# Second perceptron: the matmuls of the sixth and seventh product of a pair interleaved

### What does this kernel compute?

```python
def _moe2_ref(x, w_in, w_out) -> np.ndarray:
    h = x @ w_in
    beta = 1.0
    neg = h <= -beta
    pos = h >= beta
    g = np.where(pos, h, np.where(neg, 0.0, (h + beta) ** 2 / (4.0 * beta)))
    return (g @ w_out).astype(np.float32)
```

### What does the change do?

From the second pair on, products 6 and 7 are issued together: the waits and the two wide matmuls of product 6, the waits and the two wide matmuls of product 7, then the two narrow ones of product 6 and the two narrow ones of product 7. Each product still signals `product_ready` after its last narrow matmul. All other products, and the first pair, keep their order. The function `product` is split in two: the waits (`begin_product`) and the matmuls of one weight part (`product_of`).

```diff
+TOGETHER = ((0,), (1,), (2,), (3,), (4,), (5, 6))
...
-            def product(t, i, par, p):
+            def begin_product(t, i, p):
 
                 n = pair_number(t, i)
-                of_w, of_x, bank, begins = PRODUCTS[p]
+                of_x = PRODUCTS[p][1]
...
-                for w in (HI, LO):
-                    for j in range(2):
...
-                last.then_inc(product_ready, 1)
+
+            def product_of(t, i, par, p, w):
+
+                of_w, of_x, bank, begins = PRODUCTS[p]
+                for j in range(2):
...
+                    if w == HI:
+                        nc.tensor.matmul(banks[:, bank, :].rearrange("p (x n) -> p x n", x=2), weights, moving,
+                                         start=(begins and j == 0), stop=False, skip_group_check=True)
+                    else:
+                        last = nc.tensor.matmul(banks[:, bank, HALF:], weights, moving[:, HI, :], start=False,
+                                                stop=(j == 1), skip_group_check=True)
+                if w == LO:
+                    last.then_inc(product_ready, 1)
...
-                    for p in range(NP):
-                        product(t, i, par, p)
-                        for _ in range((EARLIER_BLOCKS if n > 0 else EARLIER_BLOCKS_AT_FIRST).get(p + 1, 0)):
+                    for together in TOGETHER if n > 0 else ((p,) for p in range(NP)):
+                        for p in together:
+                            begin_product(t, i, p)
+                            product_of(t, i, par, p, HI)
+                        for p in together:
+                            product_of(t, i, par, p, LO)
+                        for _ in range((EARLIER_BLOCKS if n > 0 else EARLIER_BLOCKS_AT_FIRST).get(together[-1] + 1, 0)):
                             down_block(*earlier(n), next(blocks))
```

More of the change, by code:

```diff
@@ L694, in product @@
-                last.then_inc(product_ready, 1)
+            def product_of(t, i, par, p, w):
+                of_w, of_x, bank, begins = PRODUCTS[p]
+                for j in range(2):
+                    if of_x[0] == "sum":
+                        moving = x_sum_split(of_x[1])[:, :, j, :]
+                    else:
+                        k, n_half = of_x[1:]
+                        moving = x_t[:, par, :, 2 * k + j, n_half * HALF:(n_half + 1) * HALF]
+                    if of_w[0] == "sum":
+                        weights = w_sums_in(i % 2)[:, j, w, of_w[1] * P:(of_w[1] + 1) * P]
+                    else:
+                        f = i + of_w[1] * SLICE_PAIRS
+                        weights = w_in[:, 2 * of_w[2] + j, w, f * P:(f + 1) * P]
+                    if w == HI:
+                        nc.tensor.matmul(banks[:, bank, :].rearrange("p (x n) -> p x n", x=2), weights, moving,
+                                         start=(begins and j == 0), stop=False, skip_group_check=True)
+                    else:
+                        last = nc.tensor.matmul(banks[:, bank, HALF:], weights, moving[:, HI, :], start=False,
+                                                stop=(j == 1), skip_group_check=True)
+                if w == LO:
+                    last.then_inc(product_ready, 1)
```

### What did one profiled run look like?

How to read it: one execution, slowest core, us unless ns; L and a number is a source line. 1 busy time by engine, 2 the same in 40 slices (tenths; PEclk the granted TensorE clock), 3 DMA queues, 4 the chain that set the end, 5 groups by cost and what they waited for, 6 DMA issues and landing times.

```text
span 1597.7 us, 26226 instructions
## 1 busy us (share of the span) xinstructions
PE 1585.9 (99%) x9582; PEld 1323.9 (83%) x9582; DVE 1090.6 (68%) x2044; ACT 762.4 (48%) x1722; POOL 249.3 (16%) x322
## 2 busy tenths in 40 slices
PE   8999999999999999999999999999999999999999
PEld 6888888888888888888887888888888888888887
DVE  5778776666767776663146777777777777777765
ACT  5564444444344444433455454545454545555543
POOL 5644031120404010000342000000000000000000
PEclk9999999999999999999999999999999999999999
DMA  9534132221313221200335353434353433444341
GB/s 195 142 87 119 34 113 53 71 83 44 119 24 106 54 80 34 67 15 16 130 96 181 106 159 102 144 98 158 106 158 106 133 119 120 131 132 132 106 132 54
DMA packets 174508, 162.11 MB, mean 101 GB/s; under 512 B 117280, under 2 KB 123424, under 8 KB 172080
## 3 DMA queue, kind: packets, MB, share of 16 engines
q0 software_dynamic: 44448, 96.54, 20.4%
q1 hardware_dynamic: 127280, 63.26, 14.3%
q10 hardware_dynamic: 2656, 0.66, 0.2%
HBM read 133.17 MB, written 27.26 MB: 100 GB/s over the span
## 4 chain that ended last, share of the span: by engine, by line
PE 98%; DVE 1%; DMA 0%; issue 0%; ACT 0%; POOL 0%; DVEq 0%; POOLq 0%
PE banks L709 25%; PE banks L705 25%; PE banks L635 24%; PE banks L689 14%; PE banks L692 7%; PE banks L805 1%; PE banks L817 1%; DMA w_in_split<-w_in_sums_split 0%; PE banks L763 0%; PE banks L646 0%; PE banks L793 0%; DVE prob_sum L1310 0%; DVE score_max L1284 0%; POOL w_out_split L505 0%; DVE prob_sum_inverse L1336 0%
## 5 line engine op out<-in xcount | busy, mean ns | idle before, releaser
L709 PE MATMUL banks<-w_out_split,hidden_split 128*128 128x512 f32 x1728 | 441.6, 391 | 1.1 <-DVE stage L1261 1.1
L705 PE MATMUL banks<-hidden_split,w_out_split 128*128 128x512 f32 x1728 | 418.4, 391 | 0.0
L635 PE MATMUL banks<-x_t_split,w_in_split 128*128 128x512 f32 x1716 | 409.2, 389 | 0.0
L705 PEld LDWEIGHTS banks<-hidden_split,w_out_split 128*128 128x128 f32 x1728 | 322.5, 188 | 67.5 <-issue 0.3
L635 PEld LDWEIGHTS banks<-x_t_split,w_in_split 128*128 128x128 f32 x1716 | 322.0, 188 | 66.7
L709 PEld LDWEIGHTS banks<-w_out_split,hidden_split 128*128 128x128 f32 x1728 | 303.8, 188 | 49.8 <-DVE stage L1261 1.5
L1060 ACT ACTIVATE banks<-banks 128x512 f32<-128x512 f32 x144 | 84.6, 587 | 378.1 <-PE banks L635 376.4
L1382 DVE TENSOR_TENSOR hidden_split<-banks,hidden_split 128x512 fp32r<-128x512 f32 x144 | 99.6, 692 | 210.8 <-ACT banks L1065 209.7
L1133 ACT COPY hidden_in_parts<-banks 128x512 f32<-128x512 f32 x288 | 169.0, 587 | 138.8 <-PE banks L692 137.3
L689 PE MATMUL banks<-x_t_split,w_in_split 128*128 128x512 f32 x720 | 225.4, 394 | 1.9 <-DMA w_in_split<-w_in_sums_split 1.9
L1457 DVE TENSOR_TENSOR hidden_in_parts<-banks,hidden_in_parts 128x512 f32<-128x512 f32 x216 | 149.4, 692 | 81.2 <-ACT hidden_in_parts L1133 57.0
(11 more groups left out here) (101 smaller groups left out, 1348.6 us busy)
## 6 DMA issues: line engine op xcount, KB each, us to landing
w_in_split<-w_in_sums_split POOLq DMA_DIRECT2D x72, 1024.0 KB, 5.5
mlp_out_t<-stage SPq DMA_DIRECT2D x9, 1024.0 KB, 3.9
v_and_probs_t<-mlp_out_t SPq DMA_DIRECT2D x9, 1024.0 KB, 4.8
shared<-in_q_dram SPq DMA_DIRECT2D x68, 128.0 KB, 3.0
shared<-in_k_dram SPq DMA_DIRECT2D x68, 128.0 KB, 3.2
v_and_probs_t<-in_v_dram SPq DMA_DIRECT2D x66, 128.0 KB, 3.3
w_in_sums_split<-stage POOLq DMA_DIRECT2D x16, 512.0 KB, 3.0
out_dram<-stage SPq DMA_DIRECT2D x8, 1024.0 KB, 6.5
```

What stands on the lines that cost most here:

```text
L635: last = nc.tensor.matmul(h_ps[:, bank, :], w_in[:, kt, w, cols], x_t[:, par, x, kt, :], start=(kt == 0 and w == HI and x == HI), stop=(kt ...
L705: last = nc.tensor.matmul(acc[:, j, :], w_out[:, of_w, w, cols], hid[:, half, x, :], start=first, stop=end)
L709: last = nc.tensor.matmul(acc[:, j, :], hid[:, half, w, cols], w_out[:, of_w, x, :], start=first, stop=end)
```

### How long did it take before?

| what | value |
|---|---|
| time, median of 3 (lowest to highest) | 1601.95 us (1599.52 to 1603.6) |
| profiled execution: time, span | 1599.54 us, 1597.7 us |
| PE busy share | 99% |
| PE share of the chain that ended last | 98% |
| granted TensorE clock, mean of the run | 1.00 |
| PE busy in the stretch 1200 to 1400 us | 200.00 of 200 us |
| DVE, ACT, POOL busy in that stretch | 148.34, 99.70, 14.82 us |
| idle time of PE before L689 in the whole run | 1.9 us, ended by a DMA |

### What was predicted before the run?

PE was taken to bound the kernel in the second perceptron. Pitch at 0 to 0.01 us per pair (under 0.7 us in all) and a wait at no cost gave no change, 1601.5 us, range 1598.5 to 1605.0.

### Did it help?

The kernel needs nearly the same time, 0.14% more.

The changed kernel takes 1603.51 us (median of 22 runs, 1601.27 to 1606.28), the kernel before 1601.03 us beside it (22 runs, 1599.34 to 1605.18). The ratio is 1.0014, with a 95% interval of 1.0008 to 1.0020: slower by a little, and clear of the measurement's uncertainty. The profiled execution has a span of 1600.4 us against 1597.7 us before.

What follows compares the result with a forecast made beforehand.

Steps and rivals of the forecast that it cites:

- slower by over 0.3%: Case of the whole kernel's time rising by more than 0.3%; chance 0.09, against 0.87 for within 0.3%.
- The bound: In the second perceptron PE is busy throughout and nothing else is near the end, so PE sets the time.
- The pitch: PE's matmuls of products 6 and 7, reordered: 0 to 0.01 us per pair, under 0.7 us in all.
- The wait: Product 7's wait for DVE's addition freeing bank 6: over 0.14 us after the addition, expected to just fit, no cost.
- The rest: ACT's copy after product 6, the addition after product 7 and the next weight-sum load come later; none reaches PE.
- 1609 us: Strongest opposing case: the addition's signal comes too late for product 7's early load, PE stalls 0.1 us in 71 pairs.

### Why was the prediction wrong on the direction?

The forecast was no change, 1601.5 us, and slower by over 0.3% was held unlikely. The time did stay within 0.3% and inside the range of 1598.5 to 1605.0 us, but it moved: 1603.51 us against 1601.03, ratio 1.0014 with an interval of 1.0008 to 1.0020. The main cause of the outcome is that the new order lengthens the distances between PE's matmuls, with no idle time of PE in the steady pairs: 10366.7 ns per pair of hidden slices in place of 10333.3, in each of the 64 steady pairs looked at. Over 71 pairs these 33.3 ns are 2.37 us of the 2.48 us. Two things make them up. One is a weight load that the wait for DVE's addition now holds back by 17 ns (20.0 of the 33.3 ns go when the wait is taken away); the other is that four narrow matmuls (256 columns) stand in a row (13.3 ns).

**The bound was right.** PE sets the time of the second perceptron. The 33.3 ns per pair came out in the time: 2.37 us by the trace, 2.48 us by the medians.

**The pitch was read wrongly.** The prediction said that the reordering costs or gives 0 to 0.01 us per pair, since narrow matmuls already ran at about 0.117 us and no seam seemed to cost much. That term is too small: four narrow ones in a row cost 13.3 ns more than two and two, 0.94 us over 71 pairs. With that alone, and the wait where it was, a pair took 10346.7 ns; with the changed order and the wait taken away it took 10346.7 ns as well, against 10333.3 before. The 0.117 us was itself a mean of an undisturbed 113.3 ns and a disturbed 119.2 ns. And the second wide pair, read as about 0.46 us, is 1211.18 - 1210.71 = 0.47 us in the timeline, where two undisturbed wide matmuls take 0.453 us: the seam was there to be seen, in the wide matmuls behind the narrow ones.

**The wait was the step that failed.** The prediction allowed the wait for DVE's addition until 0.12 us before product 7's matmul, because one load was seen that close to its matmul with nothing held up, and concluded that it would just fit, at no cost. That bound holds for plain waiting: the profile of the changed kernel shows PE idle nowhere in these pairs, and when the wait was asked for one wide matmul earlier still, so that the load started 246 ns behind the matmul ahead, a pair lost 133.3 ns, of which such a bound explains about 129. What failed is that a wait inside the bound was put at nothing. A load here normally starts 3 ns behind the start of the matmul ahead, 0.22 us before its own, and the release came 17 ns too late for that (the load started 20.0 ns behind, in every steady pair). That alone costs: with the matmuls in the old order and only the wait asked for at that earlier point, a pair took 10350.1 ns, 16.8 more than before (13 in most pairs, 27 in a quarter of them). The two terms come to 30.1 of 33.3 ns; taking the wait away from the changed kernel gave back 20.0 ns, 1.42 us over 71 pairs, so the late load costs about 3 ns more there. It isn't a price of every late load: with one narrow matmul per product, eight pairs had a load of product 5 that started 17 to 21 ns behind, and they took no longer than the others. Why it costs in one place and not in the other stays open.

**The rest was right.** ACT's copy after product 6 did come about half a microsecond later and DVE's addition after product 7 was later still (they start at 1212.85 and 1213.08 us in the pair shown); the next pair's first matmul at 1215.63 us waited for neither. And 1609 us was a fair price for a stall of 0.1 us per pair: the kernel with the wait one wide matmul earlier still, which loses 0.133 us per pair, took 1610.7 us in its one run beside 1599.94. It was only not this kernel.

What stays open is what in the chip the disturbance is. The kernel before loses 33.3 ns in each of four places of a pair, around one product or two, whether two narrow matmuls stand there or four with wide ones between, and the lengthened distances run on over two to five matmuls behind the last narrow one (six in the changed kernel). It isn't adjacency of narrow ones (with one alone per product a pair lost 141.3 ns over the undisturbed sum, against 133.3), nor a lack of slack in the weight loads (with 288 columns in place of 256 no load was late and 200 ns or more per pair were lost).

### What carries over to other kernels?

In a kernel that PE fills to 99%, a wait that is over before its matmul is due isn't yet free: compare the release with the start of the matmul ahead, where the weight load would start, not with the start of the matmul that waits. Where it comes later, measure the round, for such a load cost 13 to 27 ns in one place here and nothing in another. Don't break long even runs of matmuls of one width more often than needed, and don't expect that sorting narrow and wide ones mends it: all four other orders tried here (four narrow together, alternating, narrow first, wide together then narrow) took longer per pair in the trace than plain wide, wide, narrow, narrow. For effects of tens of nanoseconds per round, take the distance of equal points of a round from the trace; it repeats to 1 ns in the steady rounds here, where the whole time scatters by 5 us and more.

### What did the hardware show that was not expected?

- At the full granted clock (1.00, the level of 2.4 GHz) a wide matmul of 512 columns starts every 226.7 ns and a narrow one of 256 every 113.3 ns when undisturbed: in proportion, with 17/16 of a clock period per column. With 264 columns the first narrow one took 120.4 to 121.1 ns, over the proportion (116.9), with 288 it took 127.9 to 128.6 (127.5). The Trainium skill, page "TensorE: Matmul & The Clock Gate", section "Back-to-back issue gap", gives N / 2.4 + 2.5 ns for a single matmul by itself, which would be 215.8 and 109.2 ns, and about 131 ns for 512 columns in a stream of loads and matmuls; the trace of this stream disagrees with both, and the measurement decides.
- One weight load that started 18.2 ns behind the matmul ahead in place of 3.3, with more than 200 ns left to its own matmul, lengthened a pair by 16.8 ns in the mean (a wait asked for two narrow matmuls earlier, nothing else changed). In the kernel with one narrow matmul per product a load 17 to 21 ns behind, in 8 pairs, lengthened none.
- Between the end of DVE's addition and the start of the released weight load lay 52 or 53 ns in every steady pair of the changed kernel (in the pair shown 1211.680 to 1211.733 us).
- The smallest distance from a weight load of 128 columns to its matmul in the kernel before was 110 ns. The Trainium skill, page "TensorE: Matmul & The Clock Gate", section "LDWEIGHTS (loading the stationary operand)", gives P / 1.2 for a load, 106.7 ns for 128 columns. The distance is near it, the recorded duration of a load, 187 to 188 ns, is not.
